# A mixture of experts behind a linear attention: routing of the last chunks moved into the experts' block

## The diff under test

- A batch table: the first batch (chunks 0 to 6) has a semaphore of its own, `scattered0`. The first 270 rows of expert 0's region are zeroed in the attention, and the first tile loads them with no table, once that batch is scattered. If it gave expert 0 too few rows for a full tile (`few`), the same rows are done again in a tile of their own later.
- Chunk 11's rows now follow the others; `LATE` is gone.
- The split of expert 0's weights moves into attention chunks 10 and 11, to ScalarE (`round_weights`) and VectorE (`weight_rests`). `whi0` and `wlo0` share memory with attention buffers that are done with by then. Some loads of q, k and v are issued earlier in ScalarE's program.
- The block of its own is gone. Its routing steps stand in the experts' block: ranking of chunks 9 and 10 and the logits of chunk 11 ahead of the first tile, picks, ranks, counts, rows and slots between the steps of the first two tiles. Their operations are the same but for few.
- Expert 1's weights are loaded at the start of that block; the padding of regions 2 to 7 comes after the second tile's load.
- In the first tile the back transposes (`turn_y`) move from the first step to the fifth, and `turn_x` behind one `down`.
- The dense part takes its tokens in order from chunk 0; before, chunk 11 came first.

```diff
-LATE = 256
+BATCHES = ((0, 7), (7, 9), (9, 11))
...
+                if c == 1:
+                    sp.wait_ge(zero0_made, 1)
+                    sp.dma_start(xs[0:TILE, :].rearrange("(p r) d -> p r d", r=3),
+                                 zero0[:, :].unsqueeze(1).to_broadcast([TILE // 3, 3, DM])).then_inc(zeroed0, 16)
...
+            pool.wait_ge(zeroed0, 16)
             for b, (lo, hi) in enumerate(BATCHES[:2]):
                 for y in range(2):
                     pool.wait_ge(xslots_ready, 2 * b + y + 1)
                     for t in range(BP * lo, BP * hi):
                         pool.indirect_dma_start(xs, bass.IndirectOffsetOnAxis(ap=rt[f"xslot{y}"][:, t:t + 1], axis=0),
-                                                xall[:, t * DM:(t + 1) * DM], None).then_inc(scattered, 16)
+                                                xall[:, t * DM:(t + 1) * DM], None).then_inc((scattered0, scattered)[b], 16)
...
+            def round_weights(w):
+                act.wait_ge(raw0_loaded, 16 * len(first_weights))
+                act.wait_ge(s_mm, 2 * (NCH - 1))
+                part = slice(w * WC // WP, (w + 1) * WC // WP)
+                nc.scalar.copy(whi0[:, part], raw[:, part]).then_inc(hi0_split, 1)
...
+                if c == NCH - 1:
+                    round_weights(3)
...
+                if c >= 0 and there(c + 2):
+                    act.wait_ge(vp_ready, BP * (c + 1))
+                    load_v(act, c + 2)
                 if c >= 0:
                     copy_u(c, x1_mm, u_ready)
+                if c >= 0 and there(c + 3):
+                    load_q(act, c + 3)
...
+                if c == NCH - 2:
+                    for w in range(3):
+                        round_weights(w)
                 if 0 <= c < NCH - 1:
                     for bp in range(BP):
                         act.wait_ge(turn_mm, BP * c + bp + 1)
                         nc.scalar.copy(gx[:, bp, :], banks[GB + bp][:, 0:DM]).then_inc(gx_ready, 1)
-                if there(c + 5) and c + 5 >= 3:
+                if c < 0 and there(c + 5) and c + 5 >= 3:
                     act.wait_ge(kn_ready, c + 3)
                     load_k(act, c + 5)
-                if c >= 0 and there(c + 2):
-                    act.wait_ge(vp_ready, BP * (c + 1))
-                    load_v(act, c + 2)
-                if c >= 0 and there(c + 3):
-                    act.wait_ge(y_mm, BP * (c + 1))
-                    load_q(act, c + 3)
...
+            def weight_rests(lo, hi):
+                dve.wait_ge(g32_mm, NCH - 1)
+                dve.wait_ge(inv_out, 16 * NCH)
+                dve.wait_ge(kk_out, 32 * NBK * NCH)
+                for w in range(lo, hi):
+                    part = slice(w * WC // WP, (w + 1) * WC // WP)
+                    dve.wait_ge(hi0_split, w + 1)
+                    last = V.tensor_tensor(wlo0[:, part], raw[:, part], whi0[:, part].bitcast(F32), ALU.subtract)
+                    if w == WP - 1:
+                        last.then_inc(w_ready, 1)
...
+                        if c == NCH - 1:
+                            weight_rests(2, 3)
...
+                if c == NCH - 1:
+                    weight_rests(3, 4)
...
+                    if b == 0:
+                        V.tensor_scalar(few[:, :], rt["carry"][:, 0:1], float(TILE), None, ALU.is_le)
...
+                    if c == NCH - 2:
+                        weight_rests(0, 2)
...
-            @block.sync
-            def _(sp):
-                sp.wait_ge(zpad_ready, 1)
-                sp.wait_ge(pads_ready, 1)
-                pad(sp, 0)
-                sp.wait_ge(padded, 16)
-                sp.wait_ge(table_ready, 1)
-                row = sp.value_load(table[0:1, ROW:ROW + 1], min_val=0, max_val=E * region_rows - TE)
-                sp.wait_ge(scattered, 16 * 2 * NT)
-                sp.dma_start(xin[:, :, :], xs[bass.ds(row, TE), :].rearrange("(p r) d -> p r d", p=PR)).then_inc(x_loaded, 16)
...
+        xin = again(PR, RE, DM)
+        yT = again(P, JD, TE)
+        yo = again(P, RD, DM)
+        assert used[0] <= TB0 * DM
+        late_rows = xall[:, used[0]:TB0 * DM]
...
+                nc.gpsimd.memset(zpad[:, :, :], 0.0).then_inc(zpad_ready, 1)
+                nc.gpsimd.iota(iotat[:, :], pattern=[[1, MALL]], base=0, channel_multiplier=0).then_inc(consts, 1)
+                nc.gpsimd.memset(unit[:, :], 1.0).then_inc(unit_set, 1)
+                pool.wait_ge(w_ready, 1)
                 for dst, src in weights(1):
                     pool.dma_start(dst, src).then_inc(raw_loaded, 16)
+                for b, (lo, hi) in enumerate(((TS, TA), (TA, NT))):
+                    for x in range(2):
+                        pool.wait_ge(xslots_ready, 2 * b + x + 1)
+                        for t in range(lo, hi):
+                            pool.indirect_dma_start(xs, bass.IndirectOffsetOnAxis(ap=rt[f"xslot{x}"][:, t:t + 1], axis=0),
+                                                    xall[:, t * DM:(t + 1) * DM], None).then_inc(scattered, 16)
+                pool.wait_ge(unit_set, 1)
                 split(1, 32, 2)
+                pool.wait_ge(table_ready, 1)
...
+                sp.wait_ge(scattered0, 16 * 2 * TB0)
+                load(0)
+                sp.wait_ge(zpad_ready, 1)
+                sp.wait_ge(pads_ready, 1)
+                for e in range(2):
+                    pad(sp, e)
+                sp.wait_ge(table_ready, 1)
                 total = number(sp, STA + E, E, MALL)
-                for e in range(1, E):
-                    pad(sp, e)
                 row = number(sp, ROW + 1, 0, E * region_rows - TE)
-                sp.wait_ge(padded, 16 * E)
+                sp.wait_ge(padded, 16 * 2)
+                sp.wait_ge(scattered, 16 * 2 * (NT - TB0))
                 sp.wait_ge(x_filled[JD - 1], 1)
                 load(row)
+                for e in range(2, E):
+                    pad(sp, e)
+                sp.wait_ge(padded, 16 * E)
                 for at in range(2 * N, ys.shape[0], TE):
...
+                def late_picks():
+                    dve.wait_ge(ln_out, 1)
+                    noisy_logits(nc, rt, E, TA, NT, link)
+                    best(nc, rt, TA, NT, link)
+                    best_index(nc, rt, TA, NT, link)
+                    picks(nc, rt, E, TA, NT, link).then_inc(picks_ready, 1)
+                    V.tensor_tensor(dif[:, :], rt["top"][:, :, 1], rt["top"][:, :, 0], ALU.subtract).then_inc(share_in, 1)
+
+                def late_ranks():
+                    dve.wait_ge(ranks_done, 2)
+                    src, last = ranks(nc, rt, E, TA, NT, bank[TB + JD - 1], link)
+                    link(last)
+                    link(V.tensor_tensor(late[:, 0, :], src[:, NT - TA - 1, :], rt["carry"][:, :], ALU.add))
+                    link(V.tensor_tensor(late[:, 1, :], late[:, 0, :], rt["region"][:, :], ALU.add))
+                    V.tensor_copy(table[:, PAD:PAD + E], late[:, 1, :]).then_inc(pads_ready, 1)
+                    slots_to_rows(TA, NT, 2)
...
+                    link(V.tensor_tensor(cf[:, a, :], cf[:, a, :], few[:, 0:1].to_broadcast([P, E]), ALU.add))
+                    link(V.tensor_tensor(cf[:, 3, :], cf[:, a, :], cf[:, 0, :], ALU.subtract))
+                    V.scalar_tensor_tensor(out=table[:, TIL:TIL + 1], in0=cf[:, 0, 0:1], scalar=-1.0, in1=few[:, :],
+                                           op0=ALU.add, op1=ALU.add)
...
+                dve.wait_ge(scattered0, 16 * 2 * TB0)
                 for j in range(JD):
                     V.memset(yT[:, j, :], 0.0).then_inc(yT_ready[j], 1)
+                dve.wait_ge(ranks_done, 1)
+                src, last = ranks(nc, rt, E, TS, TA, bank[UB], link)
+                link(last)
+                slots_to_rows(TS, TA, 0)
+                link(V.tensor_tensor(rt["carry"][:, :], rt["carry"][:, :], src[:, TA - TS - 1, :], ALU.add))
+                dve.wait_ge(logits_done, 1)
+                link(V.tensor_copy(rt["lg"][:, TA:NT, :].rearrange("p t e -> p (t e)"), bank[UB + 1][:, 0:BP * 2 * E]))
+                magnitude(nc, rt, E, TA, NT).then_inc(exp_in, 1)
                 turned_x(1)
-                total = number(dve, STA + E, E, MALL)
-
-                for x in range(2):
-                    link(slots_of(nc, rt, E, 0, NT, first_slot[:, :], slots[x], x, link))
-
-                link(V.tensor_scalar(dif[:, :], ex[:, :], 1.0, 1e-9, ALU.add, ALU.add))
-                link(V.reciprocal(share[0][:, :], dif[:, :]))
-                link(V.tensor_tensor(share[1][:, :], share[0][:, :], ex[:, :], ALU.mult))
+                dve.wait_ge(consts, 1)
+                link(V.tensor_copy(tf[:, 0, :], iotat[:, :]))
+                V.tensor_scalar(steps_of[:, :], tf[:, 0, 0:MT], float(TE), None, ALU.mult)
+                late_picks()
...
+                        if f == (4 if isinstance(T, int) and T == 0 else 0):
                             turned_y(T, stored)
+                        if isinstance(T, int) and T == 0:
```

(164 more changed lines are left out.)

304 lines of the change are left out of this document (71 added, 233 removed).

## What the kernel has to compute

```python
# q, k, v: (4, 8, 768, 48), beta: (4, 8, 768); k_n is k with unit rows
for t in range(S):                      # attention with a delta rule
    y[:, :, t] = einsum('bhd,bhde->bhe', q[:, :, t], state)
    v_old = einsum('bhde,bhd->bhe', state, kt)
    state += bt * einsum('bhd,bhe->bhde', kt, vt - v_old)
x = y as (3072 tokens, 384)
# mixture: 8 experts, w1 (8, 384, 1024), w2 (8, 1024, 384), the two best of each token
noisy = x @ w_gate + log1p(exp(x @ w_noise)) * noise
x = sum over the two best of softmax weight * (relu(x @ w1[e]) @ w2[e])
# dense part: w_in (384, 2048), w_out (2048, 384)
h = x @ w_in
out = (h * clip(h + 3, 0, 6) / 6) @ w_out
```

## Baseline

| | before |
|---|---|
| median of 3 runs | 1277.9 us (1277.56 to 1278.91) |
| profiled execution, own time | 1277.96 us |
| its span | 1276.2 us |
| PE busy | 1199.8 us, 94% |
| DVE busy | 472.1 us, 37% |
| POOL busy | 428.6 us, 34% |
| ACT busy | 365.2 us, 29% |
| mean granted TensorE clock | 0.968 of full speed |

### Its profile

The page is one execution under the profiler, slowest core; times in us unless marked ns, Lnnn a source line. Parts: engine busy times, 40 slices in busy tenths (PEclk is TensorE's granted clock), DMA queues, the critical chain, the costliest instruction groups (busy, mean ns, idle before and its releaser), DMA issues.

```text
span 1276.2 us, 34214 instructions
## 1 busy us (share of the span) xinstructions
PE 1199.8 (94%) x14720; PEld 1141.3 (89%) x14721; DVE 472.1 (37%) x1117; ACT 365.2 (29%) x756; POOL 428.6 (34%) x527
## 2 busy tenths in 40 slices
PE   4899999999569999999999999989999999999998
PEld 4888998899569999999999999978989898989897
DVE  5433333443543323222222323353443434344432
ACT  3222223221512222222222222242332323232322
POOL 3635444447544618081707153440100102020000
PEclk8899999897779999999999999989999999999999
DMA  5335445345377131332313231430010202020101
GB/s 148 84 108 148 101 135 136 92 130 175 120 244 240 40 138 54 125 102 87 119 57 127 62 125 52 138 103 23 25 50 8 67 0 74 0 74 0 25 1 25
DMA packets 89085, 113.63 MB, mean 89 GB/s; under 512 B 57008, under 2 KB 67328, under 8 KB 88602
## 3 DMA queue, kind: packets, MB, share of 16 engines
q1 hardware_dynamic: 71241, 52.56, 14.9%
q0 software_dynamic: 12624, 47.19, 10.9%
q10 hardware_dynamic: 5120, 12.39, 3.2%
HBM read 73.50 MB, written 38.61 MB: 88 GB/s over the span
## 4 chain that ended last, share of the span: by engine, by line
PE 68%; SPq 1%; DVE 1%; DMA 1%; issue 0%; ACT 0%; DVEq 0%
PE mbank L1496 16%; PE mbank L1507 16%; PE mbank L1562 16%; PE mbank L1546 15%; PE mbank L1475 2%; PE mbank L1466 1%; PE mbank L1537 1%; SPq L924 1%; DVE wlo L1424 1%; SPq L925 1%; DMA expert_in<-zThi 0%; DMA xall<-expert_in 0%; DVE xall L1406 0%; ACT whi L1323 0%; DVE xall L1403 0%
## 5 line engine op out<-in xcount | busy, mean ns | idle before, releaser
L1384 DVE SCALAR_TENSOR_TENSOR hlo<-mbank,hhi 128x270 fp32r<-128x270 f32 x192 | 84.4, 440 | 321.3 <-ACT hhi L1293 321.3
L1293 ACT ACTIVATE hhi<-mbank 128x270 fp32r<-128x270 f32 x192 | 76.1, 396 | 326.1 <-PE mbank L1496 326.1
L1507 PE MATMUL mbank<-hhi,whi 128*128 128x270 f32 x576 | 167.7, 291 | 0.0
L1190 POOL TENSOR_TENSOR whi<-raw,unit 128x6144 fp32r<-128x6144 f32 x8 | 83.4, 10421 | 246.9 <-PE mbank L1507 233.9
L1507 PE MATMUL mbank<-hlo,whi 128*128 128x270 f32 x576 | 165.6, 288 | 0.0
L1507 PE MATMUL mbank<-hhi,wlo 128*128 128x270 f32 x576 | 165.6, 287 | 0.0
L1442 DVE SCALAR_TENSOR_TENSOR xall<-xall,mbank 128x512 f32<-128x512 f32 x96 | 65.9, 687 | 233.8 <-ACT xall L1330 233.8
L1330 ACT ACTIVATE xall<-mbank,three 128x512 f32<-128x512 f32 x96 | 66.1, 689 | 263.2 <-PE mbank L1546 263.2
L1223 POOL DMA_INDIRECT xall<-expert_out,slots x48 | 48.7, 1015 | 244.9 <-PE mbank L1537 232.6
L1562 PE MATMUL mbank<-whi,hhi 128*128 128x384 f32 x384 | 130.9, 341 | 0.1
L1562 PE MATMUL mbank<-whi,hlo 128*128 128x384 f32 x384 | 129.8, 338 | 0.0
(11 more groups left out here) (236 smaller groups left out, 2146.7 us busy)
## 6 DMA issues: line engine op xcount, KB each, us to landing
raw<-in_moe_w POOLq DMA_DIRECT2D x14, 1536.0 KB, 9.9
xall<-expert_in SPq DMA_DIRECT2D x25, 405.0 KB, 3.5
expert_out<-xall SPq DMA_DIRECT2D x24, 405.0 KB, 3.1
inverse_blocks<-F SPq DMA_DIRECT2D x12, 512.0 KB
qT<-in_q ACTq DMA_DIRECT2D x9, 512.0 KB, 7.2
out<-xall SPq DMA_DIRECT2D x48, 96.0 KB
vin<-in_v ACTq DMA_DIRECT2D x10, 384.0 KB, 5.3
kin<-in_k ACTq DMA_DIRECT2D x9, 384.0 KB, 3.8
```

The source lines that it names most:

```text
L1190: nc.gpsimd.tensor_tensor(whi[par][:, :], raw[:, :], unit[:, 0:1].to_broadcast([P, WC]), ALU.mult).then_inc(hi_split, 1)
L1293: nc.scalar.activation(hhi[:, f, :], bank[UB + b][:, 0:TE], ACT.Relu).then_inc(hhi_done[b], 1)
L1384: nc.vector.scalar_tensor_tensor(out=hlo[:, f, :], in0=bank[UB + b][:, 0:TE], scalar=0.0, in1=hhi[:, f, :].bitcast(F32), op0=ALU.max, op1= ...
L1507: last = nc.tensor.matmul(bank[YB + j][:, 0:TE], w[par][:, WH + f * DM + j * P:WH + f * DM + (j + 1) * P], h[:, f, :], start=(f == 0 and n ...
```

## On the chip

Run time went up by 1.3%.

| | before | after |
|---|---|---|
| median | 1277.78 us (1277.56 to 1278.91, 4 runs) | 1294.12 us (1292.06 to 1297.59, 4 runs) |
| ratio to before | | 1.0129, 95% interval 1.0095 to 1.0163 |
| span of the profiled execution | 1276.2 us | 1291.6 us |
| PE busy | 1199.8 us | 1202.9 us |

A forecast was written before the change was run, and what follows sets the result against it. TensorE was taken to bound the kernel wherever it has work. Starting tile 0 17.7 us earlier, less 6 us, gives nearly 12 us, or 11 us with a longer attention delay: 1267 us, range 1260 to 1274.

The forecast's parts named there:

- the price of the routing steps that share VectorE with tile 0: In tile 0, TensorE waits 4 to 5 us behind VectorE's rank, count and row steps, within about 6 us added.
- later tiles to be as before: After tile 0, the later expert tiles take the same time as before and their number is unchanged.
- The earlier start: Between attention and experts, TensorE transposes tile 0's first rows at about 340 us instead of 357.7, 17.7 us earlier.
- The delay of the attention: In the last two attention chunks, the added ScalarE copies and VectorE subtractions cost 3 us, and could cost 6.
- The loss by the clock: In tile 0, about 4 us lost to a low clock stay, since TensorE still idles before the tile.
- The sentence on how it could end slower: Half clock through tile 0 (40 us), attention delayed 6 us, tile 1's rows late: 1282 us; chance of slower 0.05.

## Review

### Why the prediction was wrong

The forecast was 1267 us in a range of 1260 to 1274, with 0.90 for faster; 1294.12 us were measured, 1.3% slower.

- **The main cause: GpSimd held VectorE for 24 us in the middle of tile 0.** The change lets GpSimd split expert 1's weights right after its last scatter, and that is where VectorE works on the table of tiles. Two operations that took 0.38 and 0.19 us before the change lasted 11.22 and 12.57 us, beside GpSimd's operations of 10.44 and 13.14 us. TensorE waited 22.1 us for the low part behind them, and tile 0 took 50.4 us. With only the split put behind these steps, TensorE's wait for VectorE fell to 1.4 us, tile 0 took 25.6 us, and the ratio to the kernel before was 0.9953 instead of 1.0129. The step of the prediction that failed is the price of the routing steps that share VectorE with tile 0: 4 to 5 us of waits for TensorE, where 22.1 us came in one piece. It took these steps at their durations of before, though the change put them beside another engine's large operations, and it never asked what GpSimd would do at that time.

- **Which operations are held.** Operations that read their two inputs from SBUF, and `tensor_scalar` from SBUF to SBUF (10.02 us beside a GpSimd operation of 10.44 us). A reduction (0.38 us), operations with one input in PSUM (0.19 us) and the low parts of the tiles, which also read PSUM (0.44 us beside a GpSimd operation of 13.28 us), were not. The Trainium skill, SBUF — State Buffer, section "Who interferes with whom", says that VectorE and GpSimd share a second pair of SBUF ports which one of them takes for a whole instruction: VectorE needs it for two inputs in SBUF against a GpSimd operation that reads SBUF, or for a fast mode of copy, cast and `tensor_scalar`, and never for `tensor_reduce`. The traces agree for the operations with two inputs in SBUF and for the reduction; that `tensor_scalar` was held fits too, but no trace shows in which mode it ran. By that rule a piece of 1.0 us would hold VectorE for 1.0 us; with the split cut into twelve pieces one operation was held for 12.08 us, through all twelve, so here the measurement goes further than the rule.

  With the second inputs moved to PSUM the holds came to 16.8 us instead of 23.8 and tile 0 took 41.8 us; with twelve pieces it took 40.1 us. The whole times, 1290.73 and 1292.5 us, hardly show it, because TensorE then waited 10.2 and 12.7 us for tile 2's rows instead of 3.6.

  One thing is not explained: the multiply was held although its recorded start, 349.79 us, is 0.53 us ahead of GpSimd's, and alone it takes 0.38 us. The same was seen with the new order of transfers alone (0.51 us ahead). GpSimd's recorded starts are rough, and no run separates that from a hold that begins early.

- **The second cause: tile 2's rows stood behind 15 other transfers.** The prediction took later tiles to be as before, and this step failed as well. Before the change eight clearings stood between the loads of tiles 1 and 2; the change added six paddings and a ninth clearing, so tile 2's load was issued at 412.43 us and TensorE waited 3.6 us for it. The wait grows when tile 0 gets shorter: with expert 1's split put late, and so the table early, it was 10.2 us and tile 1 took 34.3 us. With tile 2's rows and tile 0's store issued first as well, it was gone, tile 1 took 24.2 us, and the kernel took 1261.93 us, a ratio of 0.9873. With the rows first but the split where the change has it the ratio was 1.007 against 1.0129, with intervals that overlap. Tile 1 took 30.9 us after the change instead of 19.8; the larger part of these 11.1 us, 6.6, is a stand of TensorE at its first entry into the loop over the tiles, whose cause is open.

- **The earlier start was right, and under-sized.** 17.7 us were forecast for tile 0's transposes, 22.6 measured (335.12 instead of 357.74 us). Of these, 19 us are the block between attention and experts: from the end of the attention's last copy of y to the first transposes 25.2 us before (332.50 to 357.74) and 6.3 after (328.84 to 335.12). The other 3.7 us are the attention, which ended earlier.

- **The delay of the attention did not come.** 3 us were forecast for the splits in its last two chunks. The last chunk (between the first y copies of the last two chunks, 310.88 to 331.09 us before) took 20.2 us before and 20.2 to 20.6 in all seven kernels with the splits, and the attention ended 3.7 us earlier. The chunk before it took 30.3 us before, with the clock at 0.77 from 280 to 300 us, and 23.8 us after, with the clock at 1.00; after, a chunk of 27.1 us stands at 160 to 187 us, with the clock at 0.77 from 160 to 180 us. So that the attention ended earlier is at least in part luck, by where the clock fell. Whether the new order of loads has a part in it stayed open: with the split late, the old order gave a ratio of 1.0014 (0.9977 to 1.0051) against 0.9953 (0.992 to 0.9986).

- **The loss by the clock fits in size.** About 4 us in tile 0 were taken over from before. With both waits repaired tile 0 took 25.5 us, 5.7 more than the 19.8 of later tiles, with 1.0 us of rank matmuls and some short waits in them; the forecast had 30 us. No run takes the clock's part by itself. The Trainium skill, TensorE: Matmul & The Clock Gate, section "What's actually happening", describes two levels of this clock, 1.2 and 2.4 GHz. The trace agrees with 0.50 right after the wait for tile 2's rows (415 to 420 us) and 1.00 ahead of it.

- **The sentence on how it could end slower** named the right places (VectorE's chain in tile 0, late rows for a later tile), but not the mechanisms, and got a chance of 0.05. It priced tile 0 at 40 us by the clock at half speed; it took 50.4 us, with one wait of 22.1 us for VectorE.

### What to carry to other kernels

When a step is moved, list what every other engine does in its new place, GpSimd above all: small VectorE operations that took 0.2 us alone were held for the length of GpSimd's (10 to 13 us), and anything that waits for VectorE's queue was held with them. A VectorE operation that lasts as long as the GpSimd operation beside it is the sign to look for in a timeline. The cure that worked here was order; another place for one input and smaller pieces took 9 and 10 us off tile 0, order took 25. For a queue of transfers, count what stands ahead of each load that a tile needs next: padding and clearing that no tile awaits yet go behind it. And judge each repair by its own stretch: as long as the second wait stood, it took back part of what a repair of the first had gained.

### What was not expected of the hardware

- One VectorE operation over 31 columns stayed held for 12.08 us through twelve GpSimd operations of 1.0 us in a row, while beside the next twelve two others lasted about one each (1.30 and 1.18 us).
- `tensor_scalar` with a single input and 31 or 24 columns was held too (10.02, 13.13 and 6.77 us).
- At its first entry into the loop over tiles TensorE stood for 6.6 us with no releaser in the trace after the change, 3.0 us before, and 1.4 to 3.6 us in the experiments. What makes the difference was not tried.
- From the attention to the experts' block TensorE stood for 0.8 us in the kernel before and in two of the experiments, for 2.6 us after the change and in one, and for 6.4 to 7.7 us in three. This was not tried either.
